# Routed hidden rows transposed block by block on VectorE from PSUM, in place of eight TensorE transposes a tile

## What was changed

From tile 2 on (tiles 0 and 1 stay as they were), TensorE no longer transposes the relu rows and ScalarE no longer writes `h_rows`. VectorE reads both PSUM banks of the up product and writes `hT_rows` in SBUF with 16 block transposes of 32 partitions x 256 columns: block (g, q) goes from partition quarter g to quarter q. ScalarE then makes the relu into the high part from SBUF in two halves, and VectorE makes the low part as max(h, 0) minus the high part. Tiles of odd number get their up product in banks 3 and 4, those of even number in 1 and 2. The wait for the low part now stands before each half of `routed_down`.

```diff
+        def up_bank(n, s):
+            return 3 if s and not (isinstance(n, int) and n < 3) else 1
+        def h_quadrants(n, s, q, g):
+            b = up_bank(n, s)
+            return psf[g * Q:(g + 1) * Q, b * 512:b * 512 + F].rearrange("p (c q i) -> p c q i", q=4, i=Q)[:, :, q, :]
...
 ScalarE
-            def relu_rows(n): ... relu_half(n, half)
-            def rt_parts(n, s): ... rt_half(n, s, half)
+            def hidden_high(n, s):
+                act.wait_ge(h_flipped, 16 * (n - 1))
+                for half in range(2):
+                    A(rhh[:, s, half * 512:(half + 1) * 512], ht[:, half * 4:half * 4 + 4, :, :].rearrange("p c g j -> p (c g j)"), ACT.Relu).then_inc(rt_hi, 1)
...
 VectorE
+            def flip_hidden(n, s):
+                dve.wait_ge(rh_done, 2 * n + 3)
+                for g in range(4):
+                    for q in range(4):
+                        V.transpose(ht[q * Q:(q + 1) * Q, :, g, :], h_quadrants(n, s, q, g)).then_inc(h_flipped, 1)
+            def hidden_low(n, s):
                 for half in range(2):
-                    rt_half(n, s, half)
+                    dve.wait_ge(rt_hi, 2 * n + half + 1)
+                    V.scalar_tensor_tensor(rhl[:, s, half * 512:(half + 1) * 512], ht[:, half * 4:half * 4 + 4, :, :].rearrange("p c g j -> p (c g j)"), 0.0,
+                                           rhh[:, s, half * 512:(half + 1) * 512].bitcast(F32), ALU.max, ALU.subtract).then_inc(rt_split, 1)
...
                         with dve.If(2 * i + 2 < tiles):
                             rx(n + 2, s)
                             if s:
-                                rt_parts(n + 1, 0)
+                                flip_hidden(n + 1, 0)
+                                hidden_low(n + 1, 0)
                         if s == 0:
-                            rt_parts(n + 1, 1)
+                            flip_hidden(n + 1, 1)
+                            hidden_low(n + 1, 1)
                         results(n, s, i)
...
 TensorE
             def routed_down(n, s, wh, e, off):
-                if wh == 0:
-                    pe.wait_ge(rt_split, 2 * n + 2)
+                pe.wait_ge(rt_split, 2 * n + wh + 1)
...
-                        routed_down(n, s, 0, e, off)
-                        if s == 0:
-                            flip_hidden(n + 1)
-                        else:
-                            with pe.If(2 * i + 2 < tiles):
-                                flip_hidden(n + 1)
-                        routed_down(n, s, 1, e, off)
+                        for wh in range(2):
+                            routed_down(n, s, wh, e, off)
```

More of the change, by code:

```diff
@@ L58, in build @@
     EW = 32
+    Q = 32
     FCH = F // P
@@ L127, in build @@
     hs = at("h_rows", [P, F], F32, o + 14336)
+    ht = at("hT_rows", [P, FCH, 4, Q], F32, o + 18432)
     ys = at("y_rows", [P, 2, D], F32, o + 24640)
@@ L249, in build @@
         rt_done, rt_hi, rt_split = sem("rt_done"), sem("rt_hi"), sem("rt_split")
+        h_flipped = sem("h_flipped")
         ry_done, ry_ready, gi_copied = sem("ry_done"), sem("ry_ready"), sem("gi_copied")
@@ L881, in rt_half @@
                 A(rhh[:, s, half * 512:(half + 1) * 512], ps[:, 3 + half, :], ACT.Copy).then_inc(rt_hi, 1)
-            def relu_rows(n):
+            def hidden_high(n, s):
+                act.wait_ge(h_flipped, 16 * (n - 1))
                 for half in range(2):
-                    relu_half(n, half)
-            def rt_parts(n, s):
-                for half in range(2):
-                    rt_half(n, s, half)
+                    A(rhh[:, s, half * 512:(half + 1) * 512], ht[:, half * 4:half * 4 + 4, :, :].rearrange("p c g j -> p (c g j)"), ACT.Relu).then_inc(rt_hi, 1)
             for s in range(2):
@@ L909, in _ @@
             rx(2, 0)
-            relu_rows(1)
-            rt_parts(1, 1)
+            for half in range(2):
+                relu_half(1, half)
+            for half in range(2):
+                rt_half(1, 1, half)
             rx(3, 1)
-            relu_rows(2)
-            rt_parts(2, 0)
+            hidden_high(2, 0)
             with act.Fori(1, PAIRS) as i:
@@ L921, in _ @@
                                 rx(n + 2, s)
-                            relu_rows(n + 1)
-                            rt_parts(n + 1, 1)
+                            hidden_high(n + 1, 1)
                         else:
@@ L926, in _ @@
                                 rx(n + 2, s)
-                                relu_rows(n + 1)
-                                rt_parts(n + 1, 0)
+                                hidden_high(n + 1, 0)
         @block.vector
@@ L1325, in _ @@
             dve.wait_ge(tab_ready, 3)
-            rt_parts(1, 1)
+            for half in range(2):
+                rt_half(1, 1, half)
             rx(3, 1)
-            rt_parts(2, 0)
+            flip_hidden(2, 0)
+            hidden_low(2, 0)
             results(1, 1, None)
@@ L1693, in routed_up @@
                             m = wh * 2 * PIECE + c % (KC // 2) * F + half * 512
-                            last = three(ps[:, 1 + half, :], [(rxh[:, s, cs], rxl[:, s, cs], W[:, bass.ds(off + m, 512)],
+                            last = three(ps[:, up_bank(n, s) + half, :], [(rxh[:, s, cs], rxl[:, s, cs], W[:, bass.ds(off + m, 512)],
                                                                W[:, bass.ds(off + PIECE + m, 512)])], c == 0, c == KC - 1)
@@ L1730, in _ @@
                 pe.wait_ge(part_in[1][c], 32)
-            routed_down(1, 1, 0, e, off)
-            flip_hidden(2)
-            routed_down(1, 1, 1, e, off)
+            for wh in range(2):
+                routed_down(1, 1, wh, e, off)
             with pe.Fori(1, PAIRS) as i:
```

## The computation

```python
# attention-like stage -> x (2304 x 512); then a dense mixture of 4 experts -> x; then the routed stage:
def _moe2_ref(x, expert_emb, tau, w1, w2):          # N, D, E, F = 2304, 512, 8, 1024
    ...                                              # logits, softmax
    expert_idx = np.argmax(logits, axis=1)
    gate_w = probs[np.arange(N), expert_idx]
    for e in range(E):
        mask = expert_idx == e
        h = np.maximum(x[mask] @ w1[e], 0.0)         # rows x 1024
        out[mask] = gate_w[mask, None] * (h @ w2[e]) # rows x 512
```

## Where the time went without the edit

| what | value |
|---|---|
| median time of three runs | 1121.48 us |
| the profiled execution's span | 1119.1 us |
| PE busy | 1102.3 us (98%) |
| DVE busy | 735.7 us (66%) |
| ACT busy | 456.4 us (41%) |
| relu transposes on PE (8 each for 22 tiles) | 176, mean 272 ns |
| one tile of the routed stage, start to start | 12.29 us |

### Its profile

The page is one execution under the profiler, slowest core; times in us unless marked ns, Lnnn a source line. Parts: engine busy times, 40 slices in busy tenths (PEclk is TensorE's granted clock), DMA queues, the critical chain, the costliest instruction groups (busy, mean ns, idle before and its releaser), DMA issues.

```text
span 1119.1 us, 18575 instructions
## 1 busy us (share of the span) xinstructions
PE 1102.3 (98%) x6136; PEld 972.4 (87%) x6137; DVE 735.7 (66%) x1190; ACT 456.4 (41%) x814; POOL 657.1 (59%) x608
## 2 busy tenths in 40 slices
PE   8999999999999999999999999999999999999997
PEld 7998899988998899889998988899977888888885
DVE  4877888888875878888876779888855222222221
ACT  4773454444534544445434544454232222222221
POOL 2496877799768777789868777877522111111101
PEclk9999999999999999999999999999999999999999
DMA  9956878777712258777812257778398359479980
GB/s 243 262 141 196 278 270 285 276 253 275 270 49 76 79 187 301 259 270 269 285 51 90 65 189 260 277 276 285 125 339 342 137 188 382 156 305 368 355 312 15
DMA packets 103074, 252.97 MB, mean 226 GB/s; under 512 B 8319, under 2 KB 48255, under 8 KB 94812
## 3 DMA queue, kind: packets, MB, share of 16 engines
q1 hardware_dynamic: 98080, 237.54, 62.0%
q0 software_dynamic: 4720, 14.46, 3.6%
q10 hardware_dynamic: 203, 0.05, 0.0%
HBM read 173.09 MB, written 79.98 MB: 226 GB/s over the span
## 4 chain that ended last, share of the span: by engine, by line
PE 74%; POOL 10%; DMA 6%; issue 4%; DVE 4%; SPq 1%; ACT 1%; POOLq 0%; ACTq 0%; DVEq 0%
PE ps L1436 23%; PE ps L1438 23%; PE ps L1437 23%; DMA w_raw<-in_moe_w_dram 4%; POOL w_lo L530 2%; PE ps L1629 2%; POOL w_lo L525 1%; POOL dispatched_rows L595 1%; DMA row_tile<-dispatched_rows 1%; SPq L322 1%; PE ps L1606 1%; DVE x_rows L1048 1%; DMA q<-in_q_dram 1%; POOL w_sums L514 1%; POOL w_sums L519 1%
## 5 line engine op out<-in xcount | busy, mean ns | idle before, releaser
L1436 PE MATMUL ps<-w_hi,hT_hi 128*128 128x512 f32 x576 | 227.3, 395 | 2.2 <-DVE x_rows L1048 1.2
L1436 PE MATMUL ps<-x_ops_hi,w_hi 128*128 128x384 f32 x672 | 225.8, 336 | 0.0
L1438 PE MATMUL ps<-w_hi,hT_lo 128*128 128x512 f32 x576 | 225.3, 391 | 0.0
L1438 PE MATMUL ps<-x_ops_hi,w_lo 128*128 128x384 f32 x672 | 225.0, 335 | 0.0
L1437 PE MATMUL ps<-w_lo,hT_hi 128*128 128x512 f32 x576 | 225.0, 391 | 0.0
L1437 PE MATMUL ps<-x_ops_lo,w_hi 128*128 128x384 f32 x672 | 224.8, 335 | 0.0
L1048 DVE SCALAR_TENSOR_TENSOR x_rows<-ps,dense_probs,x_rows 128x512 f32<-128x512 f32 x270 | 192.5, 739 | 14.6 <-PE ps L1438 14.4
L539 POOL TENSOR_TENSOR w_lo<-w_raw,w_hi 128x512 fp32r<-128x512 f32 x96 | 148.3, 1567 | 12.2 <-ACT w_hi L757 8.0
L660 POOL DMA_INDIRECT out_dram<-y_rows,row_ids x22 | 22.1, 1004 | 222.1 <-DVE y_rows L1295 120.1
L1169 DVE TENSOR_TENSOR rhT_lo<-ps,rhT_hi 128x512 fp32r<-128x512 f32 x44 | 28.4, 686 | 157.1 <-ACT rhT_hi L881 157.1
L1436 PEld LDWEIGHTS ps<-w_hi,hT_hi 128*128 128x128 f32 x576 | 108.2, 188 | 25.5 <-DVE x_rows L1048 3.1
(11 more groups left out here) (231 smaller groups left out, 2013.8 us busy)
## 6 DMA issues: line engine op xcount, KB each, us to landing
w_slots<-split_parts SPq DMA_DIRECT2D x64, 1024.0 KB, 5.6
w_raw<-in_moe_w_dram SPq DMA_DIRECT2D x96, 512.0 KB, 3.6
ahead_raw<-in_moe_w_dram SPq DMA_DIRECT2D x64, 512.0 KB, 7.2
split_parts<-ahead_hi SPq DMA_DIRECT2D x64, 512.0 KB, 5.5
split_parts<-ahead_lo SPq DMA_DIRECT2D x64, 512.0 KB, 6.2
row_tile<-dispatched_rows POOLq DMA_DIRECT2D x19, 257.0 KB, 6.0
kv<-in_k_dram SPq DMA_DIRECT2D x16, 288.0 KB, 8.0
kv<-in_v_dram SPq DMA_DIRECT2D x16, 288.0 KB, 8.5
```

What stands on the lines that cost most here:

```text
L1436: mm(out_, ah, bh, start=(first and m == 0), stop=False, skip_group_check=not final or not first)
L1438: last = mm(out_, al, bh, start=False, stop=(final and m == n - 1), skip_group_check=not final or not first)
```

## A guess before measuring

The prediction took TensorE to bound the routed stage, with VectorE keeping up. 1121.5 - 17.6 (transposes removed) + 2.3 (last tile) + 1 (weight loads) = 1107 us, range 1102 to 1119 us.

## Measured

Slower: a run takes 2.6% more time than it did.

The changed kernel takes 1151.44 us (median of four runs, 1146.6 to 1153.31) against 1121.49 us before, a ratio of 1.0264 with a 95% interval of 1.0239 to 1.0289: 30 us slower, where 1107 us was forecast. The profiled execution has a span of 1151.7 us, before 1119.1.

A forecast was written before the change was run, and what follows sets the result against it.

The forecast's parts named there:

- so this hides: Routed loop: both low parts are ready about 9 us after the up product, the down product comes 11 us later.
- the 17.6 us: TensorE in the routed stage: time saved by taking eight transposes, about 0.88 us, out of each of twenty tiles.
- the forecast tile of 11.4 us: Routed stage: TensorE's time from tile start to tile start without its eight transposes, against 12.29 us before.
- The duration of a transpose: VectorE, each 256-column block transpose: about 0.34 to 0.42 us, so sixteen make 5.5 to 6.7 us a tile.
- VectorE's chain: VectorE's work for one tile, transposes plus some 4 us: 9.5 to 10.7 us, staying under TensorE's 11.4.
- The eight transposes: TensorE, tiles 2 to 21: the transposes removed from its stream, claimed to cost about 0.88 us a tile.
- The end: Last tile, no up product between: chain of 7 to 8 us against 5.4 us of down product, 2.3 us added.
- The allowance for weight loads: Last expert's weights, arriving only some microseconds ahead of use with the DMA nearly full: 1 us allowed.
- The stated other side: VectorE transposes at half rate, 0.69 us each: 15 us tile sets the pace, about 1175 us; slower overall given 0.20.

## Review

### Why the prediction was wrong

The forecast was 1107 us from 1121.5; the changed kernel took 1151.4 us.

**The main cause.** The sixteen block transposes of a tile stand on VectorE ahead of the scaling of the results and of the copy of the gates (the two columns of the row tile with each row's weight and number), and that copy is what lets GpSimd load the input rows of the tile after next. Before the change the load went out 9.0 us ahead of its use and landed in a median of 6.0 us. Behind 7.6 us of transposes it goes out only 6.7 us ahead: TensorE waited 22.7 us in all for input rows, and behind most of these waits ran 3 to 11 matmuls 0.42 us apart in place of 0.227, an estimated 7 us more. The delay feeds itself, because the late up product delays the next transposes and the next gates: two tiles took 27.4 us against 24.6. With all sixteen transposes kept, but the gates copied before them and the row load issued before the store of the results, the kernel took 1115.66 us, 36 us less. With the store put ahead of the load again it took 1152.63 us, in one run. Both together show that the moment at which the row load goes out is the cause.

**The step that failed** was "so this hides": VectorE and ScalarE need about 9 us from the up product to both low parts, the down product comes 11 us later, so nothing waits. That compares the new chain only with the moment at which TensorE needs the low parts, and leaves out what else waits behind that chain on VectorE's queue: the results, the gates, and through them the load. That moving work to an engine with 34% idle time moves everything behind it was not in the sum at all; it cost more than the 17.6 us that the change saves: 17 tile steps took 233.4 us, where the forecast tile of 11.4 us gives 194.

**The duration of a transpose** was set at 0.34 to 0.42 us and is 0.475 us. What the columns cost was right: with 128 columns less a transpose took 0.133 us less, 1.04 ns a column. The overlap of neighbours was what failed: it exists (starts 0.33 us apart when the transposes stay in one quarter of the partitions), but here each one reads or writes another quarter than the last, which costs 0.14 us each. VectorE's chain is therefore 11.4 to 12.0 us a tile, 11.65 on average, and not 9.5 to 10.7; it is just above TensorE's 11.4. With the row loads repaired this cost some 4 to 6 us: with the scaling of the results moved to ScalarE as well, that kernel went from 1115.7 us to 1111.3 and 1109.4 in two measurements, and its 17 tile steps from 198.1 us to 193.2. In the changed kernel it also makes the loop long enough to bind: with blocks that stay in one quarter for four transposes at a time, 1.7 us a tile less, it took 1111.9 us in one run (and puts rows in wrong places).

**What was right.** The eight transposes cost TensorE 0.88 us a tile as forecast (12.29 less 11.4): with half of the block transposes left out the tiles came 11.4 us apart, and the kernel took 1103.4 us. The 17.6 us were there to be had: a complete kernel with the load early, the results scaled by ScalarE and the last tile on TensorE took 1103.6 us.

**The end** was taken at 2.3 us: 7 to 8 us to the last tile's first low part, of which 5.4 are covered by the down product before. TensorE waited 4.64 us there. The transposes take 7.6 us and not 5.5 to 6.7, the first low part was done some 9.0 us after their start, and they started 1.1 us after the last matmul of the up product. From the last row transposes to the end the changed kernel takes 44.5 us against 37.4 before; two sets of TensorE transposes (1.8 us) are gone from that stretch too, so 8.9 us were added. Besides the wait, the timeline has some 1.5 us of slow matmuls behind it, and 1.6 us of slow matmuls and 0.9 us of other delay behind the last wait for input rows. With the last tile alone given back to TensorE the repaired kernel went from 1109.4 to 1103.6 us.

**The allowance for weight loads** (1 us): 1.0 us of waits for weights stood between 870 and 1120 us in the changed kernel. At the faster pace of the other kernels such waits came to nothing with half of the transposes left out, to 0.7 us with the load early, and to 0 and 3.3 us in two executions of the one whose results ScalarE scales: the term is of the right size, but smaller than this scatter.

**The stated other side** (transposes at half the rate, 1175 us) named the wrong mechanism for a slower kernel: a transpose costs 1.04 ns a column, nearly the rate of VectorE's other f32 work, and a plain copy of the same shape is only 0.026 us cheaper.

### What to carry to other kernels

When work moves to another engine, list everything that stands behind it in that engine's queue and follow each to who waits for it: a copy of two columns that frees a load buffer and a load that stood behind a store, both moved forward, were worth 36 us here; the copy alone was worth nothing. Put what frees a buffer before the long work and a load before a store that waits for results, and read from the timeline how long ahead of its use each load goes out. A software pipeline's last tile has nothing to hide behind, so it may be best left on the path with the shortest latency, even where the other path wins in the loop.

### What the runs showed of the hardware that I had not expected

- A VectorE transpose of 32x256 f32 from PSUM whose source or target quarter is not that of the one before starts 0.475 us after it, in the same quarters 0.33 us. A copy of the same shape that changes its quarter starts 0.449 us after the one before.
- A 32x32 block transpose of f32 is nearly as fast as a copy: 1.04 ns a column, and 0.209 us besides where each one changes its quarter (from 128 and 256 columns).
- Behind seven of eight waits of 2.2 to 3.7 us for the rows TensorE ran 3 to 11 matmuls 0.42 us apart in place of 0.227; the granted clock of the stretch from 870 to 1090 us was 0.94, and 1.00 where there were no such waits.
- A VectorE copy of two columns took 0.59 us beside a GpSimd subtraction in SBUF, and 0.20 and 0.42 us by turns in the kernel without it; the reason was not tested.
